# Windowed attention and four experts: one pair of token groups of the first expert moved to seven block products, and the order of work in the heads

### What is the reference?

```python
# attention: B, H, S, D = 4, 8, 576, 64; causal window of 128 with a linear bias
scores = scale * q @ k.T
scores = np.where((rel >= 0) & (rel < 128), scores - slopes * abs(rel), -1e9)
attn = softmax(scores)                      # with 1e-9 in the divisor
x = (attn @ v) as (N, DM) = (2304, 512)
# experts: E, F = 4, 1024
p = domain_probs / (domain_probs.sum(-1, keepdims=True) + 1e-9)
for e in range(4):
    h = np.maximum(x @ w1[e], 0.0)
    out += p[:, e:e+1] * (h @ w2[e])
```

### What does the change do?

The heads: the first weight pieces are spread differently over the steps; head 10 is no longer split into high and low parts (RAW); the two lots of the attention outputs are one call with one semaphore; the high parts of x are copied at the start of the step after; the shares are made at step 10 and not at step 1. The expert: rounds 4 and 5 of expert 0 become one wide group (s = 0) with quads of its own w1, loaded and made in round 3; it starts no accumulator from memory (it multiplies only), and the quads of expert 1 are made during it.

```diff
-for _j, _n in enumerate([0, 1, 2, 1, 2, 1, 2, 2, 2, 2, 4, 4, 4, 5]):
+for _j, _n in enumerate([0, 2, 2, 2, 2, 2, 2, 2, 0, 0, 4, 4, 5, 5]):
...
-LATER = (NEXP - 1) * WIDES
+LATER = 1 + (NEXP - 1) * WIDES
...
-RAW = ALONE
+RAW = ALONE + 1
...
+        MATRICES = [(0, "w1"), (0, "w2"), (0, "quads")]
+        MATRICES += [(e, kind) for e in range(1, NEXP) for kind in ("quads", "w2")]
...
-        ROUNDS = GROUPS
+        ROUNDS = GROUPS - WIDE // GROUP
...
         def later(s):
-            return 1 + s // WIDES, s % WIDES
+            return (0, WIDES - 1) if s == 0 else (1 + (s - 1) // WIDES, (s - 1) % WIDES)
...
-        def quads_beside(r):
-            return range(QUADS // 2 * (r - BESIDE), QUADS // 2 * (r - BESIDE + 1)) if r < BESIDE + 2 else ()
+        def quads_beside(f):
+            return range(f // 2, f // 2 + 1) if f % 2 else ()
...
@@ sync @@
             for r in range(BESIDE, ROUNDS):
-                for q in quads_beside(r):
-                    for c in quad_chunks(1, q):
+                for q in range(QUADS):
+                    for c in quad_chunks(0, q):
                         load_chunk(c)
...
-                for t in range(TILES):
+                for t in range(TILES) if s > 0 else ():
                     load_acc(s, t)
...
@@ gpsimd @@
-                for c in FIRST_CHUNKS.get(n - 3, ()):
+                for c in [c for j in range(n - 2) for c in FIRST_CHUNKS.get(j, ())][-STAGES:]:
                     pool.wait_ge(stage_free[c % STAGES], c // STAGES + 1)
...
-            for e in range(1, NEXP):
+            for e in range(NEXP):
                 for q in range(QUADS):
                     quad_lo(e, q)
...
@@ scalar @@
-                need(act, m_done[M4], ((e - 1) * WIDES - 1) * QUADS + q + 1)
+                if e > 0:
+                    act.wait_ge(m_done[M4], (e - 1) * WIDES * QUADS + q + 1)
...
                 if live(j - 2):
                     transposed(j - 2)
+                for r, k in group_tiles(j - 1):
+                    group_hi(r, k)
...
                 hook(j, 0, piece)
-                for r, k in group_tiles(j):
-                    group_hi(r, k)
...
                     hidden_hi(f, r, h_after[f % len(h_after)])
-                    if f % QUADS == QUADS - 1:
-                        for q in quads_beside(r)[f // QUADS:f // QUADS + 1]:
-                            quad_hi(1, q)
-                            quad_sums_hi(1, q)
+                    for q in quads_beside(f):
+                        quad_hi(0, q)
+                        quad_sums_hi(0, q)
...
@@ vector @@
+                if s == 0:
+                    dve.wait_ge(acc_kept[t % TILES], 16 * (ROUNDS + t // TILES))
+                    dve.tensor_scalar(ps[:, :], y_later[t % 2][:, :], share[:, own:own + 1], None, ALU.mult)\
+                       .then_inc(acc_later[t % 2], 1)
+                    return
...
-                if j == 1:
-                    make_shares()
...
                 if live(j - 2):
                     outputs(j - 2)
+                if j == ALONE:
+                    make_shares()
...
                     hidden_lo(f, r, h_after[f % len(h_after)])
-                    if f % QUADS == QUADS - 1:
-                        for q in quads_beside(r)[f // QUADS:f // QUADS + 1]:
-                            quad_sums(1, q)
+                    for q in quads_beside(f):
+                        quad_sums(0, q)
...
@@ tensor @@
-            def attend(n, lot):
+            def attend(n):
                 pe.wait_ge(v_in[n % VBUFS], (n // VBUFS + 1) * 16)
-                pe.wait_ge(pt_done[0], n + 1)
-                pe.wait_ge(pt_done[1], n + 1)
-                need(pe, x_done[lot], n)
-                units, q0, _ = LOTS[lot]
+                for b in range(2):
+                    pe.wait_ge(pt_done[b], n + 1)
+                    need(pe, x_done[b], n)
 
                 by_column = [[], []]
-                for u in units:
-                    mine = [(kt, at) for (w, kt, _, _, at) in BLOCKS if w == u]
-                    by_column[u % 2] += [(u, kt, at, kt == mine[0][0], kt == mine[-1][0]) for kt, at in mine]
+                for u, kt, _, _, at in BLOCKS:
+                    by_column[u % 2].append((u, kt, at, kt == max(u - 1, 0), kt == u))
...
-                    attend(j - 2, 0)
 
                     if live(j):
                         pe.wait_ge(scores_read[2], j + 1)
-                    attend(j - 2, 1)
+                    attend(j - 2)
...
-                    if g == 0:
+                    if s == 0 or g == 0:
                         for c in quad_chunks(e, q):
                             pe.wait_ge(stage_free[c % STAGES], c // STAGES + 1)
```

More of the change, by code:

```diff
@@ L235, in attention_experts @@
         pt_done = [sem(f"pt_done{j}") for j in range(2)]
-        o_ready = [sem(f"o_ready{j}") for j in range(2)]
+        o_ready = sem("o_ready")
         x_done = [sem(f"x_done{j}") for j in range(2)]
@@ L278, in hook, with chunk_of @@
                     piece(r, *HOOKS[at][n])
-        def chunk_of(e, which, c):
-            return (2 * e + (which == "w2")) * CHUNKS + c
+        MATRICES = [(0, "w1"), (0, "w2"), (0, "quads")]
+        MATRICES += [(e, kind) for e in range(1, NEXP) for kind in ("quads", "w2")]
+        def chunk_of(e, kind, c):
+            return MATRICES.index((e, kind)) * CHUNKS + c
         def tile_chunks(e, which, f):
@@ L288, in quad_chunks @@
         def quad_chunks(e, q):
-            at = chunk_of(e, "w1", q * STAGES)
+            at = chunk_of(e, "quads", q * STAGES)
             return range(at, at + STAGES)
@@ L295, in chunk_place @@
             m, at = divmod(c, CHUNKS)
-            if m % 2 == 0 and m > 0:
+            e, kind = MATRICES[m]
+            if kind == "quads":
                 q, i = divmod(at, STAGES)
                 at = (q + QUADS * (i // 2)) * PER_TILE + i % 2
-            return m // 2, m % 2, slice(at * CHUNK, (at + 1) * CHUNK)
+            return e, kind == "w2", slice(at * CHUNK, (at + 1) * CHUNK)
         def group_cols(g):
@@ L369, in load_v @@
             def load_v(n):
-                need(sp, o_ready[1], n - VBUFS + 1)
+                need(sp, o_ready, n - VBUFS + 1)
                 sp.dma_start(v_raw[n % VBUFS][:, :], va[n:n + 1, :, :].rearrange("a p c -> (a p) c"))\
@@ L405, in acc_uses @@
             def acc_uses(s, t):
-                return GROUPS + s * 2 + t // TILES
+                return ROUNDS + s * 2 + t // TILES
             def load_acc(s, t):
@@ L463, in _ @@
                     load_x(s + 1, 0)
-                if g == 0:
+                if s > 0 and g == 0:
                     for f in range(FT):
@@ L477, in _ @@
                     store_acc(s, t)
-                    if t + TILES < WIDE_TILES:
+                    if s > 0 and t + TILES < WIDE_TILES:
                         load_acc(s, t + TILES)
@@ L532, in quad_lo @@
             def quad_lo(e, q):
-                n = ((e - 1) * QUADS + q) * 7
+                n = (e * QUADS + q) * 7
                 srcs = [(i, stage[at][:, :], stage_free[at]) for i, at in W_RAW]
-                pool.wait_ge(w_sum_done, len(W_SUMS) * ((e - 1) * QUADS + q + 1))
+                pool.wait_ge(w_sum_done, len(W_SUMS) * (e * QUADS + q + 1))
                 srcs += [(i, w_sum(i), stage_free[2] if i == W_SUMS[0] else wc_sums_split) for i in W_SUMS]
@@ L584, in quad_sums_hi @@
             def quad_sums_hi(e, q, some=range(len(W_SUMS))):
-                n = (e - 1) * QUADS + q
+                n = e * QUADS + q
                 for m in some:
@@ L621, in transposed @@
                     act.wait_ge(pt_ready[b], n + 1)
-                    need(act, o_ready[1], n)
+                    need(act, o_ready, n)
                     act.activation(pt[:, b * BANKC:(b + 1) * BANKC], pt_bank[b][:, :], ACT.Copy).then_inc(pt_done[b], 1)
@@ L715, in weights_lo @@
                 dst, hi = (w2_lo, w2_hi) if two else (w1_lo, w1_hi)
-                dve.wait_ge(stage_hi[s], c // STAGES + 1 - e * QUADS)
+                dve.wait_ge(stage_hi[s], c // STAGES + 1 - (e + 1) * QUADS)
                 dve.tensor_tensor(dst[:, cols], stage[s][:, :], hi[:, cols].bitcast(F32), ALU.subtract)\
@@ L722, in quad_sums @@
                 a11, a12, a21, a22 = [stage[at][:, :] for at in range(STAGES)]
-                n = ((e - 1) * QUADS + q) * len(W_SUMS)
-                if e == 1 and q == 0:
+                n = (e * QUADS + q) * len(W_SUMS)
+                if e == 0 and q == 0:
                     dve.wait_ge(k_lo_done, NHEAD - RAW)
-                need(dve, wc_sums_split, ((e - 1) * QUADS + q) * (len(W_SUMS) - 1))
+                need(dve, wc_sums_split, (e * QUADS + q) * (len(W_SUMS) - 1))
                 for c in quad_chunks(e, q):
@@ L784, in add_later @@
                 dve.wait_ge(y_later_ready[t % 2], s * TILES + t // 2 + 1)
-                dve.wait_ge(acc_in[t % TILES], 16 * (s * 2 + t // TILES + 1))
+                if s == 0:
[3 more added lines that the diff above has]
```

(28 more changed lines are left out.)

### Where does the old version spend its time?

One profiled execution on the slowest core, in us unless ns is written; L12 is line 12 of the kernel. 1 busy time (PEld: TensorE's weight loads), 2 busy tenths in 40 slices (PEclk: granted clock), 3 DMA queues, 4 the chain that ended last, 5 costly groups with the idle time before them and its releaser, 6 DMA issues.

```text
span 908.2 us, 14058 instructions
## 1 busy us (share of the span) xinstructions
PE 882.6 (97%) x5016; PEld 786.8 (87%) x5016; DVE 524.9 (58%) x1375; ACT 375.1 (41%) x1007; POOL 168.1 (19%) x185
## 2 busy tenths in 40 slices
PE   7889999999999999999999999999999999999998
PEld 5669789888889989889889799898898898998986
DVE  7995987886444365725628647347168266363331
ACT  4777666565234135404227235134065162241320
POOL 3487433431043100000007200000052200000000
PEclk8989999999999999999999999999999999999999
DMA  6665353431311204230331442322232423303112
GB/s 227 207 207 167 109 177 101 124 139 35 107 47 59 94 34 151 93 114 26 105 128 47 140 139 60 115 82 69 100 111 93 144 88 105 104 10 119 47 35 70
DMA packets 53011, 93.73 MB, mean 103 GB/s; under 512 B 5584, under 2 KB 26064, under 8 KB 52944
## 3 DMA queue, kind: packets, MB, share of 16 engines
q1 hardware_dynamic: 48912, 76.34, 26.1%
q10 hardware_dynamic: 4032, 16.52, 5.6%
HBM read 69.24 MB, written 23.59 MB: 102 GB/s over the span
## 4 chain that ended last, share of the span: by engine, by line
PE 81%; DVE 7%; DMA 5%; issue 2%; POOL 2%; ACT 1%; SPq 1%; DVEq 0%; ACTq 0%; POOLq 0%
PE bank L1113 31%; PE bank L1095 19%; PE bank L1057 11%; PE bank L1048 10%; DMA stage<-w 4%; PE bank L1019 3%; PE bank L1034 3%; PE bank L994 3%; POOL wc_lo L541 2%; DVE probs L873 1%; DMA acc_dram<-acc 1%; DVE probs L834 1%; PE bank L981 1%; SPq L379 1%; DVE acc L786 0%
## 5 line engine op out<-in xcount | busy, mean ns | idle before, releaser
L1095 PE MATMUL bank<-xc_hi,wc_hi 128*128 128x384 f32 x504 | 170.0, 337 | 4.1 <-ACT snap L607 3.3
L1113 PE MATMUL bank<-w_hi,hs_hi 128*128 128x512 f32 x432 | 168.3, 390 | 1.2 <-DVE hs_lo L778 1.2
L1095 PE MATMUL bank<-xc_lo,wc_hi 128*128 128x384 f32 x504 | 168.6, 335 | 0.0
L1095 PE MATMUL bank<-xc_hi,wc_lo 128*128 128x384 f32 x504 | 168.6, 334 | 0.0
L1113 PE MATMUL bank<-w_hi,hs_lo 128*128 128x512 f32 x432 | 168.4, 390 | 0.0
L1113 PE MATMUL bank<-w_lo,hs_hi 128*128 128x512 f32 x432 | 168.3, 390 | 0.0
L607 ACT ACTIVATE snap<-bank 128x384 f32<-128x384 f32 x108 | 52.7, 488 | 228.0 <-PE bank L1095 227.9
L786 DVE SCALAR_TENSOR_TENSOR acc<-bank,share,acc 128x512 f32<-128x512 f32 x54 | 40.5, 750 | 138.5 <-PE bank L1113 138.5
L541 POOL TENSOR_TENSOR wc_lo<-stage,wc_hi 128x256 fp32r<-128x256 f32 x36 | 28.1, 812 | 430.2 <-DVE w_sums L735 430.2
L1095 PEld LDWEIGHTS bank<-xc_hi,wc_hi 128*128 128x128 f32 x504 | 94.6, 188 | 8.6 <-ACT snap L607 5.4
L778 DVE SCALAR_TENSOR_TENSOR hs_lo<-snap,hs_hi 128x384 fp32r<-128x384 f32 x108 | 63.7, 590 | 60.2 <-ACT hs_hi L617 58.5
(11 more groups left out here) (88 smaller groups left out, 1422.5 us busy)
## 6 DMA issues: line engine op xcount, KB each, us to landing
stage<-w SPq DMA_DIRECT2D x128, 128.0 KB, 2.5
qk_raw<-qk ACTq DMA_DIRECT2D x28, 576.0 KB, 3.8
acc_dram<-acc SPq DMA_DIRECT2D x54, 256.0 KB, 2.0
acc<-acc_dram SPq DMA_DIRECT2D x54, 256.0 KB, 2.7
xs<-x_dram SPq DMA_DIRECT2D x16, 768.0 KB, 5.1
v_raw<-va SPq DMA_DIRECT2D x32, 160.0 KB, 2.6
x_dram<-x SPq DMA_DIRECT2D x4, 1152.0 KB, 6.1
out<-acc SPq DMA_DIRECT2D x18, 256.0 KB, 2.0
```

Source lines behind the costliest of these rows:

```text
L1095: last = pe.matmul(ps[:, 0:GROUP], wt[:, w], xt[:, at], start=first and k == 0 and m == 0, stop=k == HALF_K - 1 and m == 2, skip_group_che ...
L1113: last = pe.matmul(y_later[t % 2][:, :], ht[:, h], wt[:, f * DM:(f + 1) * DM], start=at == 0 and m == 0, stop=at == FT - 1 and m == 2)
```

### How long did it take before?

| what | value |
|---|---|
| median of three runs | 911.84 us |
| the profiled execution, its own time | 910.05 us |
| its span | 908.2 us |
| TensorE busy over the span | 882.6 us (97%) |
| VectorE, ScalarE, GpSimd busy | 524.9, 375.1, 168.1 us |
| mean granted TensorE clock, full is 1 | 0.992 |
| 23 to 46 us: TensorE, VectorE, ScalarE, GpSimd busy | 19.34, 22.25, 17.42, 9.63 of 23.00 us |
| 46 to 70 us: the same, granted clock | 19.51, 22.45, 17.50, 20.12 of 24.00 us, 0.86 |
| 100 to 150 us: the same | 49.85, 41.95, 29.53, 20.06 of 50.00 us |
| 250 to 300 us: TensorE busy | 50.00 of 50.00 us |

### What happened to the run time?

Slower: a run takes 1.7% more time than it did.

The kernel after takes 926.9 us (median of 4 runs, 925.95 to 932.75) against 912.35 us of the kernel before on the same chip: ratio 1.0174, 95% interval 1.0146 to 1.0201. It is slower by 14.6 us between the medians and by 15.9 us by the ratio (0.0174 times 912.35). The profiled execution took 925.99 us, its span is 924.2 us.

What follows compares the result with a forecast made beforehand. It took VectorE to bound the heads and TensorE the kernel from the tenth head on. Round 3 and the wide group lose 11 us, the heads win 6.5: net 4.5 us slower, 916 us, range 906 to 924.

Steps and rivals of the forecast that it cites:

- its other side: Round 3: quads and x hidden behind its outputs, only 3 us of waiting, 905 us; faster by over 0.5% got 0.22.
- The saving of 4.2 us for 24 matmuls: Expert 0's first layer: the wide group has 168 products, two rounds had 192; 24 fewer save 4.2 us.
- a term for the quads: Expert 0's wide group: it also makes expert 1's quads, costing 2 to 3 us more.
- Waits of 4 to 8 us for the hidden tiles: Round 3: TensorE waits 4 to 8 us because hidden tiles 6 and 7 come behind the third quad.
- 5 to 7 us for x: Start of expert 0's wide group: x loads behind the last quad's pieces and VectorE prepares it, costing another 5 to 7 us.
- the prediction said 11: Round 3 and the wide group: 15 us added less 4 us saved, 11 us lost.
- 6.5 us won in the heads: Heads: merged attend saves 3.5 us, moved shares and unsplit head 10 about 3 us; 6.5 us won together.
- the merged attention outputs: Heads: the merged attend balances two column halves, 1.03 us becoming about 0.85, 22 times: 3.5 us won.
- The other 3 us: Heads: shares leave the VectorE-bound stretch and head 10 is no longer split: about 3 us won.

### Why was the prediction right in its direction and wrong in its size?

The prediction was 916 us, range 906 to 924; the kernel takes 926.9 us. Slower was right; the loss of 15.9 us (1.74%) was more than three times the 4.5 us forecast. Two numbers of its working do not follow from its own terms, and neither would have changed the outcome: 22 times 0.18 us are 4.0 and not 3.5 us, and with 3 us of waits in place of the 12 in the sum its other side comes to 907 and not 905 us.

The main cause of the outcome: the new wide group of expert 0 can only start when its own w1 has been turned into quads and its x made ready, and both now happen one after the other inside a single round of 33 us. Four stage buffers and GpSimd's low parts let a quad through every 7.1 us, the first not before 12 us into the round (its pieces land behind the store of x), x is loaded behind the last quad's pieces, and VectorE needs 13.8 us more for x. The chain is 48.4 us long, so TensorE stood 12.5 us and ran part of the rest at a lower clock. With the edits of the heads taken out the kernel still took 927.7 us; with x moved forward in this chain, and no work removed, 917.2 us; with GpSimd's part of these quads cut to an eighth, 919.3 us.

Point by point:

- **The saving of 4.2 us for 24 matmuls** was right as a price (174 ns each) but was hardly received: the wide group took 65.0 us where the two rounds took 66.1. Like every group that makes the next expert's quads it is slower than the 61.9 us of one that does not (the kernel before shows 64.7 us for its own such groups), and its first 48 products ran at 216 ns. The prediction had a term for the quads (2 to 3 us more), none for the slower products.
- **Waits of 4 to 8 us for the hidden tiles and 5 to 7 us for x** were right: 5.4 and 6.5 us. Adding them as separate costs was wrong as a mechanism. With the quads moved behind the hidden tiles the first wait vanished, the second grew to 15.9 us, and the time stayed at 927.4 us. There is one chain, and TensorE's waits are what is left over of it.
- **The clock was not in the sum.** Round 3 became longer by 15.4 us, the waits in it are 12.5 us; the rest, 2.9 us, stands beside a granted clock of 0.77 from 260 to 275 us, and the first products after the second wait cost 2.0 us more than at full clock (48 times 216 less 174 ns). So the tail (round 3 and what follows) lost 13.4 us in the traces where the prediction said 11; by the times, the new tail with the old heads lost 14.4 us (ratio 1.0158, 11.2 to 17.5 us).
- **The step that failed: 6.5 us won in the heads.** With the heads' edits alone the kernel took 913.5 us, ratio 1.0003 (0.9984 to 1.0023): nothing. Of the 11.4 us by which the forecast fell short this is 6.2 us, the tail about 3.4 us; the rest is within the spread of the runs.
- **Of this, 3.5 us were to come from the merged attention outputs,** by the idea that their matmuls run at once in two halves of the columns and that the longer half sets the time. The timelines show one head's 18 matmul records over the same 1.10 us in both kernels, and from the outputs of head 17 to those of head 31 both take 103.1 us, where 14 heads at 0.18 us would have given 2.5 us. Balancing the halves changed nothing.
- **The other 3 us were to come from the shares and the unsplit head 10.** The shares were to leave the stretch that VectorE bounds, but at step 10 they still lie in it: they fill 2.1 us of the chain of waits (62.5 to 64.6 us in the kernel after), where they filled 2.5 us before (11.9 to 14.4 us). What the new heads do gain lies ahead of that: head 0's outputs came at 17.5 to 18.8 us in the six kernels with them, and at 19.0 and 22.7 us in the two with the old heads, too far apart to size it. Then, from the outputs of head 10 to those of head 17, they lose 4 us (58.3 to 58.8 us in six traces, 54.5 and 54.8 us with the old heads). Some 2.5 us of this lie before head 12's outputs, where ScalarE waits 6.3 to 6.9 us for weight pieces against 2.7 and 2.8 us. That the new spread of the pieces took back what was gained is argued from these rows; no run changed the spread by itself.
- **The heads' end is a poor witness.** It was at 240.0, 243.3 and 243.5 us in the kernels before, after and with the heads' edits alone, and at 244.7 us with the old heads and the new tail; most of the 4.7 us between the two with the same old heads is there at head 0. The 3.3 us that two traces seemed to show were not in the times.

What is left open: with x ready in time the kernel still took 917.1 us, 0.57% more than before. There the wait had moved into the wide group, where TensorE stood 5.4 us for ScalarE, in the longer of the two waits because ScalarE waited for a piece of expert 1's quad, and lost 2.4 us more behind it at a lower clock. A form in which the quads are made much earlier, beside the heads, was not tried; the memory of the split weights is that of the attention buffers until the heads end.

### What carries over to other kernels?

Before a stage is replaced by one with fewer products, lay out the serial chain that must feed it (buffers, loads, sums, splits) and compare its length with the time in front of it: here 48 us of chain stood in 33 us of round, and saved matmuls could not pay for it. Waits on one engine do not add up: take away the nearer and see whether the later grows by as much. Work moved to another step is won only if it leaves the chain there too: the shares did not. Do not read a gain or a loss of 3 us in an early stage from its end in one execution of each kernel; time that part alone, and compare the stretch between the same two points of the work in several traces.

### What did the runs show of the hardware?

- VectorE's sums and low parts of two operands in SBUF are stretched while GpSimd works: 0.92 to 1.10 us against 0.54 to 0.56 us for a 128x384 sum, three 128x384 low parts 3.07 us against 1.49 us, and GpSimd's four low parts took 4.1 us against 2.8 us. With GpSimd's operations cut to 32 columns the sums of x took 0.55 us each. The Trainium skill, "SBUF — State Buffer", section "Who interferes with whom", says that a VectorE operation with both inputs in SBUF contends with GpSimd's reads; the traces agree.
- The granted TensorE clock fell in and behind stretches where TensorE waited (0.77, 0.96 and 0.73 on the mean, 1.00 before them), and with one wait of 15.9 us it was 0.58 from 276 to 292 us. The Trainium skill, "TensorE: Matmul & The Clock Gate", section "What's actually happening", has the throttled clock as the default that activity releases; the traces agree.
- One attention head's output matmuls (64 stationary columns, into two halves of the partitions) took the same time in both orders. The timeline of the kernel before:

```profile
105.28 1.10 PE L1019 MATMUL bank<-pt,v_raw 128*64 128x128 f32 x18
```

and of the kernel after:

```profile
107.15 1.10 PE L1027 MATMUL bank<-pt,v_raw 128*64 128x128 f32 x18
```

Whether the two halves overlap at all these rows can't tell.
